# Removing the idle TensorE products between the first three score pairs

## What was changed

The two calls of `keep_clock` in the loop over the slots are taken out, each of which issued two products in each of the first three slots: twelve products of 128x128 by 128x512. The five that stand ahead of the loop stay.

```diff
             for m in range(EARLY_SLOTS):
                 if m < PAIRS:
                     score_pair(m)
-                if m < W_LAG_EARLY:
-                    keep_clock(2, IDLE_BANK)
                 if pair_at(m, T_LAG_EARLY) is not None:
                     transpose_pair(m - T_LAG_EARLY)
-                if m < W_LAG_EARLY:
-                    keep_clock(2, IDLE_BANK)
                 if pair_at(m, W_LAG_EARLY) is not None:
                     weigh_pair(m - W_LAG_EARLY)
```

## What the kernel has to compute

```python
# q, k, v: (2, 8, 768, 64); x: (1536, 512)
def _attn_ref(q, k, v, n_sink, window):          # n_sink 4, window 128
    scores = scale * np.matmul(q, k.transpose(0, 1, 3, 2))
    keep = is_sink | in_window                   # key < 4, or 0 <= query - key < 128
    scores = np.where(keep, scores, -1000000000.0)
    scores = scores - np.max(scores, axis=-1, keepdims=True)
    a = np.exp(scores)
    a = a / (np.sum(a, axis=-1, keepdims=True) + 1e-09)
    return np.matmul(a, v)

def _moe_ref(x, w_in, w_out):                    # (512, 2048), (2048, 512)
    h = x @ w_in
    return (h * (1.0 / (1.0 + np.exp(-1.702 * h)))) @ w_out

def _moe2_ref(x, w_gate, w_val, w_out):          # (512, 1536) twice, (1536, 512)
    return (1.0 / (1.0 + np.exp(-(x @ w_gate))) * (x @ w_val)) @ w_out
```

## The kernel as it stood

| what | us |
|---|---|
| median of three runs | 676.93 |
| lowest and highest run | 676.68, 679.08 |
| the profiled execution | 677.1 |
| its span, first to last instruction | 675.3 |
| TensorE busy (PE) | 666.4, 99% of the span |
| VectorE (DVE) | 248.8, 37% |
| ScalarE (ACT) | 371.7, 55% |
| GpSimd (POOL) | 347.9, 52% |

### Its profile

One profiled execution on the slowest core, in us unless ns is written; L12 is line 12 of the kernel. 1 busy time (PEld: TensorE's weight loads), 2 busy tenths in 40 slices (PEclk: granted clock), 3 DMA queues, 4 the chain that ended last, 5 costly groups with the idle time before them and its releaser, 6 DMA issues.

```text
span 675.3 us, 10187 instructions
## 1 busy us (share of the span) xinstructions
PE 666.4 (99%) x3489; PEld 541.8 (80%) x3489; DVE 248.8 (37%) x697; ACT 371.7 (55%) x791; POOL 347.9 (52%) x424
## 2 busy tenths in 40 slices
PE   8999999999999999999999999999999999999998
PEld 5568888888888888888888888888888887888886
DVE  5953444354333332444435333433332223211112
ACT  5756667576656654766767665655444445333321
POOL 4775455574564543655657455444355556444420
PEclk9999999999999999999999999999999999999999
DMA  7551432543322330443254242212142233322001
GB/s 268 171 179 63 141 99 104 154 151 102 126 94 79 110 94 31 156 141 113 91 175 137 95 141 79 77 64 64 42 168 102 94 140 127 108 94 94 0 1 62
DMA packets 23138, 73.13 MB, mean 108 GB/s; under 512 B 3344, under 2 KB 3728, under 8 KB 23088
## 3 DMA queue, kind: packets, MB, share of 16 engines
q1 hardware_dynamic: 22800, 71.96, 32.4%
q10 hardware_dynamic: 288, 0.53, 0.2%
HBM read 69.34 MB, written 3.15 MB: 107 GB/s over the span
## 4 chain that ended last, share of the span: by engine, by line
PE 92%; DVE 1%; ACT 0%; issue 0%; DVEq 0%; ACTq 0%
PE ps L957 23%; PE ps L959 23%; PE ps L958 23%; PE ps L1036 5%; PE ps L1038 5%; PE ps L1037 5%; PE ps L878 1%; PE ps L943 1%; PE ps L942 1%; PE ps L944 1%; PE ps L879 1%; PE ps L888 1%; PE ps L889 1%; PE ps L951 1%; PE ps L887 0%; PE ps L918 0%
## 5 line engine op out<-in xcount | busy, mean ns | idle before, releaser
L494 POOL TENSOR_TENSOR w_lo<-w_raw,w_hi 128x256 fp32r<-128x256 f32 (+1 forms) x336 | 277.1, 856 | 269.0 <-ACT w_hi L541 268.8
L957 PE MATMUL ps<-x_hi,w_hi 128*128 128x512 f32 (+2 forms) x488 | 196.6, 403 | 0.0
L959 PE MATMUL ps<-x_hi,w_lo 128*128 128x512 f32 (+2 forms) x488 | 189.8, 389 | 0.0
L958 PE MATMUL ps<-x_lo,w_hi 128*128 128x512 f32 (+2 forms) x488 | 189.8, 389 | 0.0
L541 ACT ACTIVATE w_hi<-w_raw 128x1024 fp32r<-128x1024 f32 (+1 forms) x81 | 101.2, 1249 | 42.9 <-PE ps L1038 26.6
L758 DVE SCALAR_TENSOR_TENSOR ps<-squashed,ps 128x512 f32<-128x512 f32 x84 | 58.2, 692 | 153.3 <-PE ps L959 88.3
L565 ACT ACTIVATE g_hi<-ps 128x512 fp32r<-128x512 f32 x84 | 50.1, 597 | 110.0 <-DVE ps L758 110.0
L959 PEld LDWEIGHTS ps<-x_hi,w_lo 128*128 128x128 f32 x488 | 91.6, 188 | 19.3
L957 PEld LDWEIGHTS ps<-x_hi,w_hi 128*128 128x128 f32 x488 | 91.8, 188 | 13.8 <-issue 0.7
L958 PEld LDWEIGHTS ps<-x_lo,w_hi 128*128 128x128 f32 x488 | 92.1, 189 | 13.0
L763 DVE TENSOR_TENSOR g_lo<-ps,g_hi 128x512 fp32r<-128x512 f32 x84 | 58.1, 691 | 49.5 <-ACT g_hi L565 49.3
(11 more groups left out here) (101 smaller groups left out, 828.9 us busy)
## 6 DMA issues: line engine op xcount, KB each, us to landing
w_raw<-in_w SPq DMA_DIRECT2D x36, 768.0 KB, 4.4
w_raw<-in_w SPq DMA_DIRECT2D x48, 512.0 KB, 3.3
k_raw<-in_k_t SPq DMA_DIRECT2D x36, 128.0 KB, 4.4
q_raw<-in_q_t SPq DMA_DIRECT2D x32, 128.0 KB, 4.1
out_x<-out_sb SPq DMA_DIRECT2D x12, 256.0 KB, 2.8
v_raw<-in_v_t SPq DMA_DIRECT2D x9, 256.0 KB, 4.5
k_window<-in_k_early SPq DMA_DIRECT2D x3, 520.0 KB, 4.5
out_sb<-in_q_early SPq DMA_DIRECT2D x3, 256.0 KB, 4.4
```

Source lines behind the costliest of these rows:

```text
L494: pool.tensor_tensor(w_lo[:, slot, at:at + part], w_raw[:, slot, at:at + part], w_hi[:, slot, at:at + part].bitcast(F32), ALU.subtract).th ...
L957: pe.matmul(ps[:, bank, to], hi, act_hi, start=first, stop=False, skip_group_check=True)
L958: pe.matmul(ps[:, bank, to], hi, act_lo, start=False, stop=False, skip_group_check=True)
L959: return pe.matmul(ps[:, bank, to], lo, act_hi, start=False, stop=last, skip_group_check=True)
```

## On the chip

About level: a run takes 0.42% more time than it did.

Over 20 runs of each kernel the median went from 676.86 to 680.36 us, 3.50 us more. The ratio of the two kernels over all runs is 1.0042, 95% interval 1.0026 to 1.0059, which is 2.8 us. The kernel before itself falls into two groups, eleven executions at 675.58 to 676.93 us and nine at 677.47 to 679.29, so that its median depends on which group is the larger. The executions after also spread wider: 675.95 to 684.10 us. The profiled execution of the kernel after took 677.36 us, with a span of 675.5 us, and is one of its shorter ones.

What follows compares the result with a forecast made beforehand. TensorE, full from 60 us on, was taken to decide the end; a loss of 1.8 us from slow early pairs against a gain of about 0.9 us gave 0.9 us net, 677.8 us, range 675.9 to 683.5.

Steps and rivals of the forecast that it cites:

- That the end moves with the early pairs: TensorE from 60 us on: busy 611.88 of 615 us, so earlier gains or losses move the end nearly in full.
- The gain at the second pair, some 0.9 us: Second pair's scores, at 6.91 us: without four products ahead they start some 0.9 us earlier, at an unchanged rate.
- That the clock rises later because TensorE's work breaks off near 5 us: TensorE's early pairs: unbroken work since 1.31 us now stops near 5 us, so the rise from 1.2 GHz comes later.
- A slow pair costs about 1 us: Each attention pair at the lower clock: scores 0.53 us more, transposes and weighing about as much again, about 1 us.
- the slow pairs fill TensorE, so that the speed comes after two or three of them: Early attention pairs: slow work keeps TensorE full, so the clock rises after two or three pairs; 1.8 us on average.
- The sum's term of 1.8 us: Early attention pairs: average loss from slow pairs before the clock rises, 1.8 us, leaving 0.9 us net.
- The rival of a clock that stays low through all sixteen pairs: All sixteen attention pairs at the lower clock: some 1.3 us for each of fifteen, near 696 us; slower given 0.26.

Runs made afterwards that it cites:

- the second trace of the kernel after: The kernel after the change, unchanged against itself, run once more to trace another execution; 678.05 us.

## Looking back

### Why the prediction was right in direction and range, and too small in its loss

It forecast 677.8 us from 676.93, with 683.5 as the upper bound; measured were medians of 680.36 against 676.86, so 3.5 us where 0.9 had been forecast. By the ratio of all runs, 1.0042, the loss is 2.8 us, and in a second timing of both kernels the medians were 681.16 against 678.52, 2.6 us apart.

- **The main cause.** Without the products TensorE runs the first attention pairs at 1.2 GHz for longer, and in some executions for much longer. Put back alone, the eight products of the second and third slots leave no loss that the runs resolve: 677.76 against 678.09 us for the kernel before timed beside it, ratio 1.0001 (0.9984 to 1.0017). In a traced execution of the kernel after that took 683.42 us the scores of eight pairs took 1.24 us instead of one pair's, and that made the first feed-forward product 6.08 us late, of a span 6.3 us longer. How much of the median's loss is the clock's was not measured: the kernel before, too, has executions some 2 us longer than others at a granted clock of 1.000.
- **That the end moves with the early pairs: right.** The prediction took TensorE's full occupation from 60 us on to mean that what is lost before arrives at the end. In the long execution 6.08 us of delay at the first feed-forward product became 6.3 us of span.
- **The gain at the second pair, some 0.9 us: right.** Its scores started at 6.07 us instead of 6.91, 0.84 us earlier, released by the first pair's masking.
- **That the clock rises later because TensorE's work breaks off near 5 us: right in two traces of three.** In two traces of the kernel after the rise came behind the fourth and the eighth pair. In a third, with the same work up to that point, the clock had already risen by 6.06 us, and fell back behind 8.6 us, after a stretch in which TensorE was busy 1.28 of 2.60 us; over the next 3.6 us it was granted at 0.53. The prediction did not think of a fall. With only the first slot's products put back, the mean granted clock of ten executions went from 1.000 (676.35 to 678.26 us) down to 0.987 (683.33 us).
- **A slow pair costs about 1 us: right from the fourth pair on, too much for the second and third.** In the long execution the fourth to eighth pairs cost 1.16 us each, 5.82 us over five pairs. The second and third, where TensorE still waits for VectorE (1.26 us ahead of the third), cost 0.81 us together: from the second pair's scores to the fourth's it took 5.01 us (6.07 to 11.08) against 4.20 before (6.91 to 11.11).
- **The step that failed: "the slow pairs fill TensorE, so that the speed comes after two or three of them".** The premise held from the fourth pair on: in the long execution TensorE was busy 16.88 of the 17 us between 11 and 28 us. The conclusion did not: it ran at the lower level all that time. The traces of the kernel after have three, one and seven slow pairs more than the kernel before. The sum's term of 1.8 us was also not the product of its own factors, since two or three pairs at about 1 us are 2 to 3 us. The trace with three more slow pairs lost only 0.28 us at the first feed-forward product, so the number of slow pairs is what was too small: if the clock alone made the loss of the medians (2.6 to 3.5 us), then, since the gain of 0.84 us and the 0.81 us of the second and third pairs nearly cancel, it stands for two to three pairs from the fourth on at 1.16 us, four to five slow pairs in all. That is an estimate. The rival of a clock that stays low through all sixteen pairs, put at 696 us, occurred in no run: the longest execution was 684.1 us.

On this the Trainium skill, "TensorE: Matmul & The Clock Gate", Part 1, says that the half-rate clock is the default, which activity releases, and that how many matmuls run slow varies from run to run of the same kernel. The traces agree with both: the first scores run at 1.24 us in every one, and one and the same kernel had one, three and seven more slow pairs. If busy time in a profile is read as that activity, the long execution disagrees: TensorE was occupied almost without a gap for 17 us before the clock rose at about 28 us. What distinguishes that work from the 512-column products, under which the clock came up before 7 us, was not isolated.

### What to carry to other kernels

Products that compute nothing can earn their time where TensorE waits for another engine at the start of a kernel: here they cost 0.84 us at the second pair and saved some 3 us net. Price them with the duration of one and the same instruction form early and late in the trace, not with the granted clock alone, and test them slot by slot: here eight of the twelve sufficed. When a change touches what the clock depends on, one trace can be misleading; look at the spread of the runs and take a trace of a long execution before naming a cause.

### What the runs showed of the hardware that was not expected

**A granted clock of 1.00 at half speed.** In the traced execution of 683.42 us the records read 1.00 from 11 to 28 us, while the scores took 1.24 us. In another, behind a fall of the clock, the same 1.24 us stood beside a granted 0.53. The duration is the surer sign.

**Narrow products are not cheap.** With all twelve products in place but 64 columns wide instead of 512, the median was 679.66 us, against 678.52 for the kernel before. Products of 64 columns took half the time of products of 512 (1.06 against 2.07 us for four, both at the lower level), not an eighth.

**A two-element addition that waits for GpSimd.** In the second trace of the kernel after an early lead was lost on VectorE, not on TensorE: the sixth pair's scores started 0.35 us earlier than before (15.39 against 15.74), the sixteenth's 0.79 us later (39.80 against 39.01), all at full speed. The timeline of VectorE in that execution, with one such addition, and then that of GpSimd:

```profile
35.46 0.08 DVE L693 DVE_READ_ACCUMULATOR2_ANT neg_max<- 128x1 f32 x1
35.46 1.13 DVE L710 TENSOR_SCALAR guarded<-total 128x2 f32<-128x2 f32 x1
36.67 0.17 DVE L726 RECIPROCAL ps<-guarded 128x2 f32<-128x2 f32 x1
```

```profile
35.29 1.27 POOL L471 TENSOR_TENSOR k_lo<-k_raw,k_hi 128x512 fp32r<-128x512 f32 x1
36.64 1.26 POOL L474 TENSOR_TENSOR q_hl<-q_raw,q_hl 64x512 fp32r<-64x512 f32 x1
```

The addition of 128x2 elements takes 0.17 us when undisturbed; here it ends at 36.59 us, where GpSimd's subtraction ends (36.56). Over the sixteen pairs the excess was 4.74 us in that execution and 2.44 in the traced one before. With the eight products of the second and third slots put back it was 4.68 us in the traced execution, which lost 2 us behind the tenth pair at full speed. So this wait can cost as much as lies between the shorter executions of the kernel before (675.58 to 676.93 us) and its longer ones (677.47 to 679.29); that it sets them apart is not shown, since only one execution of that kernel was traced. The Trainium skill, "SBUF — State Buffer", section "SBUF: two separate sides", has a port pair that GpSimd and certain operations of VectorE hold one at a time for a whole instruction. The rows agree with it, but no run moved the addition or the subtraction to prove it.
